# A block's g_lo subtraction between the two halves of VectorE's attention work in the first tile

**Profile.** One profiled execution on the slowest core, in us unless ns is written; L12 is line 12 of the kernel. 1 busy time (PEld: TensorE's weight loads), 2 busy tenths in 40 slices (PEclk: granted clock), 3 DMA queues, 4 the chain that ended last, 5 costly groups with the idle time before them and its releaser, 6 DMA issues.

```text
span 849.1 us, 15998 instructions
## 1 busy us (share of the span) xinstructions
PE 840.8 (99%) x6427; PEld 701.9 (83%) x6427; DVE 332.3 (39%) x563; ACT 370.1 (44%) x685; POOL 230.2 (27%) x218
## 2 busy tenths in 40 slices
PE   9999999999999999999999999999999999999998
PEld 8988888888888888888888888888888888888886
DVE  7755343423433342331444433333333333333333
ACT  4643332232223223222665644446544447444444
POOL 5879405222330422221654220003120004100000
PEclk9999999999999999999999999999999999999999
DMA  9565213312421331223032000000100000100001
GB/s 261 176 203 132 77 31 101 87 47 67 120 77 43 90 90 43 73 76 96 32 118 75 1 1 0 1 1 2 75 0 1 1 0 1 75 1 0 1 1 74
DMA packets 38300, 49.93 MB, mean 59 GB/s; under 512 B 5938, under 2 KB 30515, under 8 KB 38227
## 3 DMA queue, kind: packets, MB, share of 16 engines
q1 hardware_dynamic: 37696, 48.72, 19.6%
q10 hardware_dynamic: 530, 0.20, 0.1%
HBM read 36.11 MB, written 4.72 MB: 48 GB/s over the span
## 4 chain that ended last, share of the span: by engine, by line
PE 98%; DVE 1%; issue 1%; POOL 0%; ACT 0%; DVEq 0%; POOLq 0%; ACTq 0%
PE h L1489 24%; PE acc L1517 23%; PE h L1561 21%; PE acc L1664 11%; PE pair L1664 8%; PE a_bank L1664 4%; PE pair L1406 2%; PE pair L1377 1%; PE a_bank L1320 1%; PE a_bank L1419 1%; PE a_bank L1343 0%; PE pair L1362 0%; PE pair L1369 0%; PE acc L1311 0%; PE pair L1320 0%
## 5 line engine op out<-in xcount | busy, mean ns | idle before, releaser
L1489 PE MATMUL h<-xs,win_hi 128*128 128x512 f32 (+1 forms) x636 | 174.0, 375 | 1.7 <-DVE g_lo L1191 1.7
L1191 DVE TENSOR_TENSOR g_lo<-h,g_hi 128x512 fp32r<-128x512 f32 (+1 forms) x106 | 67.8, 641 | 235.9 <-ACT g_hi L820 235.9
L1489 PEld LDWEIGHTS h<-xs,win_hi 128*128 128x128 f32 x636 | 112.8, 188 | 23.1 <-issue 2.0
L1262 DVE TENSOR_TENSOR g_lo<-arena,g_hi 128x512 fp32r<-128x512 f32 (+1 forms) x97 | 67.1, 692 | 133.2 <-ACT g_hi L950 133.2
L820 ACT ACTIVATE g_hi<-h 128x512 fp32r<-128x512 f32 (+1 forms) x106 | 59.3, 559 | 125.5 <-PE acc L1517 124.7
L1254 DVE TENSOR_TENSOR arena<-h,arena 128x512 f32<-128x512 f32 (+1 forms) x97 | 66.5, 686 | 102.5 <-ACT arena L963 85.9
L816 ACT ACTIVATE h<-h 128x512 f32<-128x512 f32 (+1 forms) x106 | 57.5, 543 | 110.6 <-PE h L1489 107.4
L947 ACT ACTIVATE arena<-arena 128x512 f32<-128x512 f32 (+1 forms) x97 | 61.1, 629 | 93.6 <-DVE arena L1254 93.6
L607 POOL TENSOR_TENSOR arena<-arena 112x1024 f32<-112x1024 f32 x20 | 48.4, 2421 | 182.2 <-DMA arena<-in_rk 176.5
L963 ACT ACTIVATE arena<-h 128x512 f32<-128x512 f32 x96 | 56.6, 590 | 80.6 <-PE h L1561 80.2
L1517 PE MATMUL acc<-g_hi,wout_lo 128*128 128x512 f32 (+1 forms) x318 | 84.9, 369 | 0.0
(11 more groups left out here) (178 smaller groups left out, 1346.5 us busy)
## 6 DMA issues: line engine op xcount, KB each, us to landing
mid<-in_wts SPq DMA_DIRECT2D x24, 384.0 KB, 6.2
arena<-in_rk SPq DMA_DIRECT2D x46, 192.0 KB, 3.4
xs<-xt SPq DMA_DIRECT2D x117, 48.0 KB, 2.0
arena<-in_k SPq DMA_DIRECT2D x22, 192.0 KB, 3.6
arena<-in_r SPq DMA_DIRECT2D x22, 192.0 KB, 3.7
arena<-in_v SPq DMA_DIRECT2D x22, 192.0 KB, 3.6
arena<-in_wts SPq DMA_DIRECT2D x8, 384.0 KB, 3.3
out<-mid SPq DMA_DIRECT2D x4, 768.0 KB, 3.2
```

The source lines that it names most:

```text
L1191: dve.tensor_tensor(g_lo[:, g % 2, cols], h_cols(g), f32(g_hi[:, g % 2, cols]), ALU.subtract).then_inc(glo_done, 1)
L1262: dve.tensor_tensor(g_lo[:, g % 2, cols], h_of(n)[:, cols], f32(g_hi[:, g % 2, cols]), ALU.subtract).then_inc(glo_done, 1)
L1489: ins = pe.matmul(hb, w[:, f, kd, :], x_part(lo, par, kd)[:, c0:c1], start=i + kd == 0, stop=i == 2 and kd == KD - 1)
```

**Old kernel.**

- time, median of the runs: 852.98 us
- the two lower runs: 852.74, 852.98 us
- the profiled execution: own time / span: 850.9 / 849.1 us
- PE busy: 840.8 us, 99% of the span
- VectorE busy: 332.3 us, 39%
- ScalarE busy: 370.1 us, 44%
- GpSimd busy: 230.2 us, 27%
- chain that ended last: PE 98%, DVE 1%, issue 1%
- granted TensorE clock: 0.9 or more in all 40 slices

**Computes.**

```python
for t in range(S):                       # S = 768, per batch and head
    cur = u * k_t (outer) v_t
    y_t = r_t @ (state + cur)
    state = w * state + k_t (outer) v_t
x = y laid out as (3072, 384)
h = x @ w_in;  x = (h * sigmoid(1.702 h)) @ w_out      # 384 -> 2048 -> 384
h = x @ w_in2; out = (h * tanh(softplus(h))) @ w_out2
```

**Change tried.** In tile 0, for the batches from the fifth on (batches 4 to 7 in `SCORES[0]`), VectorE no longer runs `later_rest` directly behind `later_first` at step s, but at step s+1, and there it comes behind `split_g(s+2)`. `later_first` ages the state, masks the first half of the scores and adds the first update. `later_rest` masks the second half, ages the state again, makes the diagonal and adds the second update. No operation is added or dropped. The other tiles and the first four batches keep their order, and no other engine's program changes.

```diff
                         diagonal(SCORES[t][s])
                     else:
                         later_first(SCORES[t][s])
-                        later_rest(SCORES[t][s])
+                        if t:
+                            later_rest(SCORES[t][s])
+                if t == 0 and SCORES[t].get(s - 1, 0) >= B:
+                    later_rest(SCORES[t][s - 1])
                 if s in BURST[t]:
                     n = BURST[t][s]
                     ahead = MERGED <= n < NT * B - 1
```

**Outcome.** New time over old: 1.0041, so close to no change.

The changed kernel took 856.01 us (median of 6 runs, 854.05 to 856.78), the kernel before 852.8 us beside it (median of 6; one of these six took 2971 us). The ratio is 1.0041, with a 95% interval of 1.0024 to 1.0059: some 3.2 us slower, 0.4%.

The account below looks back on a forecast made before the run. TensorE, busy 99% of the span, was taken to bound the kernel. Exchanging 1.7 us of waits for some 2.5 to 5 us gave a net of about +1.6 us: 854.6 us, between 852.4 and 856.8 us.

Parts of the forecast that it names:

- The wait for g_lo turns into a wait for the state: Tile 0, moved batches: TensorE's 1.7 us of g_lo waits exchanged for some 2.5 to 5 us of waits.
- 0.4 to 1.5 us that the forecast gave for it: Batch 4's outputs on TensorE: taken to be like batch 6, starting 0.4 to 1.5 us later.
- Batch 5, a new wait of about 0.7 us: Batch 5's outputs: later_rest would end near 65.45, TensorE began them at 64.71, so about 0.7 us of new wait.
- Batch 6, 0.4 to 1.5 us later than before by the state: Batch 6's outputs: later_rest would end at 77.7 to 78.8, so outputs that began at 77.32 start 0.4 to 1.5 us later.
- the way to the other side: Moved rest takes 2.08 in place of 3.36 us for batches 4 and 6; outputs up to 1 us earlier, time about 851.8.
- The sum: All moved batches: 1.7 us of waits exchanged for some 2.5 to 5 us, a net of about +1.6 us.
- 0 to 1 us for batch 7: Batch 7's outputs: blocks of 512 and more room, so 0 to 1 us.

Follow-up runs that it names:

- second measurement: The unaltered changed kernel run once more against the unaltered kernel before, on one chip: 856.28 us against 851.67 us, ratio 1.0054.

**Why the prediction was right, and which term was missing.**

The kernel became slower by 3.2 us at the first measurement and by 4.6 us at the second. The main cause is new waits of TensorE in the steps where `later_rest`, VectorE's second part of the attention of batches 4 to 7, was moved: 5.0 us of waits in each of two traces of the change, against 1.7 and 0.6 us in two traces of the kernel before. Of the 5.0 us, 3.0 us are waits for the attention state that the moved work writes last, and 2.0 us are waits for GpSimd. The forecast was 854.6 us, +1.6 us, for 852.4 to 856.8: the side and the range were right, and the new waits for the state were the forecast mechanism. That the range held is in part luck, since it made room for terms that did not come and had none for GpSimd.

- **"The wait for g_lo turns into a wait for the state": right.** Both waits for g_lo went, and three for the state came, since the moved work starts only behind the next block, while TensorE asks for its result at the very step. With only batch 4 moved, its 1.1 us wait for g_lo was a 1.6 us wait for the state; that 0.5 us lies in the 0.4 to 1.5 us that the forecast gave for it.
- **Batch 5, a new wait of about 0.7 us: right.** It was 0.73 us.
- **Batch 6, 0.4 to 1.5 us later than before by the state: wrong.** 0.62 us of waiting for the state stood where 0.61 us for g_lo had been. The moved work took 2.06 us (78.93 to 80.99) in place of 3.36 us; it had fallen out of the stretch in which it was slow, beside an operation of GpSimd, which the forecast had named as the way to the other side. Batch 7 had no wait for the state.
- **The sum does not follow from its terms.** The 0.7 us for batch 5, 0.4 to 1.5 us each for batches 4 and 6 and 0 to 1 us for batch 7 were counted as later starts against the kernel before, whose waits for g_lo are in these starts already. They add up to a net of 1.5 to 4.7 us. The forecast made them some 2.5 to 5 us and took the 1.7 us of old waits off once more, for a net of 1.6 us.
- **The sum left out GpSimd: the term that was missing.** The forecast followed the moved work to TensorE alone. The moved work also holds the diagonal of the scores, and GpSimd waits for batch 5's diagonal before it prepares batch 6. That diagonal came 4.0 us later (66.14 in place of 62.13); counted from the start of block 10's g_lo, just ahead of the first moved work, it came 4.2 us later in the trace whose clock fell and 2.7 us later in the one whose clock stayed up, both against the first trace of the kernel before. GpSimd stood 9.8 in place of 5.7 us, in the second traces 8.3 in place of 4.7 us, and TensorE waited 1.61 us in both traces for the k that GpSimd multiplies by the decay, and 0.41 us for the next. With batch 5 alone moved, the kernel took 2.7 us more than before, with this wait of 1.6 us the larger of the two new ones. The list of waits could not show it: in the kernel before, the k was ready 0.05 us before TensorE used it, a chain with no slack that had never cost anything.
- **The clock was not in the forecast.** Behind a wait of 1.6 us the granted clock fell to half for some 3 us in one trace of the change. In the other it stayed up. Both have the same waits, and from block 10's g_lo to the first step of tile 1 they took 69.64 and 68.13 us: the clock cost 1.5 us. At the first measurement the four executions of the change with a mean clock of 0.999 or more took 854.05 to 856.14 us, and the two below 856.46 and 856.78 us: most of the loss is there without a fall of the clock. At the second measurement four of five executions of the change had a mean clock of 0.998 or less, and two of the fourteen of the kernel before. So the clock is a part of the medians on top of the waits; how large in the mean, the runs don't settle.

The waits account for the rest. At the second measurement, with the clock up in both traces, they grew from 0.6 to 5.0 us, by 4.4 us; the stretch from block 10's g_lo to tile 1 grew by 4.3 us (63.80 to 68.13) and the kernel by 4.6 us. The first trace of the kernel before has a wait of 1.1 us for g_lo at batch 4 that the second has not, so against that one the stretch grew by 3.1 us: what the change costs depends on whether that wait comes.

Two attempts to take away GpSimd's share show why it could not simply be subtracted. With GpSimd's two weight blocks put ahead of its wait, the 1.6 us went, but batch 5's wait for the state grew by 0.9 us, as VectorE's aging of the state took 1.01 us beside them in place of 0.35 and its copy of the diagonal 0.96 us in place of 0.74; the kernel took 3.7 us more than the kernel before. With mask and diagonal left early and only the state moved, both waits for GpSimd went, but the aging took 4.85 us beside GpSimd's work, TensorE waited 3.8 us for batch 5's state, and the kernel took 3.9 us more. Neither shows a gain over the change (3.2 and 4.6 us), which was not run on their chip.

**What to carry to other kernels.**

When a block of work is moved on one engine, list every semaphore that it raises and follow each to its reader, engines off the critical path included; then read the slack in front of the bounding engine (when was the operand ready, when was it used), not only its waits. Work whose result is asked for at step s+1 gained nothing here by being put behind an operand of step s+1: the wait changed its name, from 1.1 us for g_lo to 1.6 us for the state at batch 4 and from 0.61 to 0.62 us at batch 6. And on an engine that is 99% busy the most that such a change can give is the sum of its waits there, here 1.7 us in 853.

**What the hardware showed that was not expected.**

- **VectorE's aging of the state, an operation on two operands in SBUF, stood through four whole operations of GpSimd.** It takes 0.35 us alone. With the diagonal left at its old place it took 4.85 us (62.49 to 67.34) while GpSimd ran one operation of 2.39 and three of 0.99 us back to back. The Trainium skill ("SBUF — State Buffer", section "SBUF: two separate sides") calls the port pair that both engines share an exclusive lock, held for the whole instruction, and not a split of bandwidth; this trace agrees, and shows besides that VectorE did not get in between GpSimd's back-to-back operations until the fourth had run.
- **Starts 0.01 to 0.02 us apart went either way.** In one trace of the kernel before, batch 4's aging started at 51.47, 0.02 us after a GpSimd operation, and took 1.22 us; in the other it started at 51.84, 0.01 us after one, and took 0.35 us, and GpSimd's operation took 1.24 in place of 1.02 us. The first trace has the wait of 1.1 us at batch 4, the second has not.
- **The same wait of 1.6 us at batch 4 was followed by a half clock in one trace and by a full one in three others**, at the same place of the same order of work. The wait of 1.6 us for GpSimd was followed by a half clock with only batch 5 moved, and by a full one in both traces of the change. The two levels seen were 0.50 and 1.00 of 2.4 GHz.
- **TensorE stood 1.3 to 1.6 us, waiting for nothing that the profile shows, in six of the eight traces**, of both kernels. The wait ends between 138.9 and 143.9 us, always 25.3 to 25.6 us behind the g_lo taken at tile 1's step 0, so at one place of the program. What it is stays open.
